# Swapping the two token blocks of every second head in the result bank of a linear-attention kernel

**Trace summary.** How to read it: one execution, slowest core, us unless ns; L and a number is a source line. 1 busy time by engine, 2 the same in 40 slices (tenths; PEclk the granted TensorE clock), 3 DMA queues, 4 the chain that set the end, 5 groups by cost and what they waited for, 6 DMA issues and landing times.

```text
span 990.7 us, 23706 instructions
## 1 busy us (share of the span) xinstructions
PE 955.2 (96%) x10696; PEld 805.2 (81%) x10696; DVE 605.2 (61%) x918; ACT 287.8 (29%) x567; POOL 52.7 (5%) x38
## 2 busy tenths in 40 slices
PE   5889988999999999999999999999999999999998
PEld 4878987878888888888888888888888888888886
DVE  6586966874886488467736996544544445445443
ACT  5545234133313522242323222221222122212211
POOL 0000000000000000000001872000000000000000
PEclk9999999999999999999999999999999999999999
DMA  5663044015103400510003332010010010000000
GB/s 165 205 186 110 3 121 133 2 48 159 49 2 106 116 34 3 166 54 34 3 2 131 109 96 80 1 44 21 1 64 1 1 64 1 32 1 1 33 0 32
DMA packets 18741, 59.75 MB, mean 60 GB/s; under 512 B 2417, under 2 KB 2673, under 8 KB 18641
## 3 DMA queue, kind: packets, MB, share of 16 engines
q1 hardware_dynamic: 18640, 58.25, 19.0%
HBM read 48.80 MB, written 9.44 MB: 59 GB/s over the span
## 4 chain that ended last, share of the span: by engine, by line
PE 83%; DVE 11%; issue 3%; ACT 2%; DMA 1%; SPq 0%; DVEq 0%; ACTq 0%
PE banks L914 36%; PE banks L899 35%; PE banks L790 6%; PE banks L837 2%; DVE pos L672 2%; DVE gh L676 2%; PE banks L818 1%; DVE gl L683 1%; PE banks L851 1%; PE banks L805 1%; DVE A L595 1%; DVE W L580 1%; PE banks L861 1%; DVE K L560 1%; DMA W<-in_w_dram 1%
## 5 line engine op out<-in xcount | busy, mean ns | idle before, releaser
L914 PE MATMUL banks<-gh,wsp 128*128 128x512 f32 (+1 forms) x1248 | 398.2, 377 | 0.6 <-DVE y2T L712 0.3
L914 PEld LDWEIGHTS banks<-gh,wsp 128*128 128x128 f32 x1248 | 230.6, 188 | 43.5 <-DVE gl L683 0.9
L914 PE MATMUL banks<-gl,wsp 128*128 128x512 f32 (+1 forms) x624 | 232.9, 373 | 0.0
L899 PE MATMUL banks<-xh_even,wsp 128*128 128x512 f32 (+1 forms) x672 | 206.3, 368 | 1.7 <-ACT xh_even L449 1.7
L899 PE MATMUL banks<-xh_odd,wsp 128*128 128x512 f32 x576 | 195.0, 393 | 0.6 <-issue 0.6
L688 DVE SCALAR_TENSOR_TENSOR pos<-pos,banks 128x512 f32<-128x512 f32 x96 | 66.0, 688 | 175.2 <-ACT pos L480 175.2
L672 DVE SCALAR_TENSOR_TENSOR pos<-neg,minus_slopes,pos 128x512 f32<-128x512 f32 (+1 forms) x112 | 86.8, 775 | 105.2 <-ACT pos L472 104.9
L480 ACT ACTIVATE pos<-banks,three 128x512 f32<-128x512 f32 x96 | 66.3, 691 | 283.9 <-PE banks L899 283.9
L899 PEld LDWEIGHTS banks<-xh_even,wsp 128*128 128x128 f32 x672 | 124.5, 193 | 21.7 <-ACT xh_even L449 2.0
L914 PEld LDWEIGHTS banks<-gl,wsp 128*128 128x128 f32 x624 | 117.6, 189 | 19.7
L899 PEld LDWEIGHTS banks<-xh_odd,wsp 128*128 128x128 f32 x576 | 108.1, 188 | 23.7 <-ACT xh_odd L449 0.8
(11 more groups left out here) (64 smaller groups left out, 656.8 us busy)
## 6 DMA issues: line engine op xcount, KB each, us to landing
stage<-in_w_dram SPq DMA_DIRECT2D x32, 384.0 KB, 3.4
K<-in_k_dram SPq DMA_DIRECT2D x12, 448.0 KB, 3.9
R<-in_r_dram SPq DMA_DIRECT2D x12, 448.0 KB, 6.3
W<-in_w_dram SPq DMA_DIRECT2D x12, 448.0 KB, 4.6
KU<-in_k_dram SPq DMA_DIRECT2D x11, 448.0 KB, 3.8
A<-in_r_dram SPq DMA_DIRECT2D x11, 448.0 KB, 5.2
V<-in_v_dram SPq DMA_DIRECT2D x12, 384.0 KB, 6.3
xin<-x_dram SPq DMA_DIRECT2D x6, 768.0 KB, 5.7
```

Source lines behind the costliest of these rows:

```text
L899: last = nc.tensor.matmul(psum[i % HR][:, 0:n], w_[a][:, k_ * 128:(k_ + 1) * 128], x_[b][:, k_, to:to + n], start=(k_ == 0 and j == 0), st ...
L914: last = nc.tensor.matmul(psum[YBANK + window][:, 0:n], w_[a][:, window * 128:(window + 1) * 128], g_[b], start=(f == 0 and j == 0), stop= ...
```

**Starting point.**

- median of 3 runs: 992.69 us (992.55 to 996.04)
- profiled execution, its own time: 992.98 us
- span of the profiled execution: 990.7 us
- TensorE busy: 955.2 us, 96%
- VectorE busy: 605.2 us, 61%
- ScalarE busy: 287.8 us, 29%
- GpSimd busy: 52.7 us, 5%

**Task.**

```python
# attention: batch 4, heads 8, seq 768, head_dim 48
for t in range(S):
    kt, vt, rt, wt = (k[:, :, t], v[:, :, t], r[:, :, t], w[:, :, t])
    cur = np.einsum('bhd,bhe->bhde', u[None] * kt, vt)
    y[:, :, t] = np.einsum('bhd,bhde->bhe', rt, state + cur)
    state = wt[:, :, :, None] * state + np.einsum('bhd,bhe->bhde', kt, vt)
# then on 3072 tokens x 384 features, d_ff 2048
h = x @ w_in;  x = (np.maximum(h, 0.0) + alpha * np.minimum(h, 0.0)) @ w_out
h = x @ w_in2; out = (h * np.clip(h + 3.0, 0.0, 6.0) / 6.0) @ w_out2
```

**Change tried.** The results of the second heads (`a` = 1) are written to the other half of the bank's partitions: rows `TB * (b ^ a)` in place of `TB * b`. So block 0 of a second head stands on partitions 64 to 127 and block 1 on 0 to 63. ScalarE puts them right on the way to `Yt`: the copy of the first heads stays one copy of 128 partitions, that of the second heads becomes two copies of 64 partitions, crossed. `yt_ready` counts three in place of two per visit, and the waits on it are counted accordingly (`emptied`, `turn_y`).

```diff
@@ copy_y
-                    for a in range(2):
-                        dst = Yt[:].rearrange("p n k i -> p n (k i)").rearrange("p n (a e) -> p n a e", a=2)[:, :, a]
-                        src = psum[pair_banks(c, x)[a]][:, 0:8 * D].rearrange("p (n e) -> p n e", n=2)
+                    for a, n, rows, to in ((0, C, 0, 0), (1, TB, TB, 0), (1, TB, 0, TB)):
+                        dst = Yt[to:to + n].rearrange("p n k i -> p n (k i)").rearrange("p n (a e) -> p n a e", a=2)[:, :, a]
+                        src = psum[pair_banks(c, x)[a]][rows:rows + n, 0:8 * D].rearrange("p (n e) -> p n e", n=2)
                         nc.scalar.copy(dst, src).then_inc(yt_ready, 1)
@@ results
                     def to(p, a, b):
-                        return psum[at[a]][TB * b:TB * (b + 1), p * D:(p + 1) * D]
+                        rows = TB * (b ^ a)
+                        return psum[at[a]][rows:rows + TB, p * D:(p + 1) * D]
@@ turn_y, and alike in emptied
-                    pe.wait_ge(yt_ready, 4 * c + 2 * (g + 1))
+                    pe.wait_ge(yt_ready, 6 * c + 3 * (g + 1))
```

More of the change, by code:

```diff
@@ L219, in emptied @@
             elif kind == "y":
-                engine.wait_ge(yt_ready, 4 * c + 2 * (g + 1))
+                engine.wait_ge(yt_ready, 6 * c + 3 * (g + 1))
             else:
```

**Effect.** The kernel now needs 0.58% less time.

The changed kernel takes 988.26 us (median of 6 runs, 986.76 to 989.44), the kernel before beside it 993.44 us (median of 6): a ratio of 0.9942, with a 95% interval from 0.9925 to 0.9959. So it became 5.2 us faster; forecast were 8.9, and 984.0 us. The 988.26 lies outside the forecast's own range (981.5 to 986) and 0.2 us inside the wide one (979.5 to 988.5). The profiled execution took 988.0 us with a span of 986.1.

The account below looks back on a forecast made before the run. TensorE was taken to bound the kernel from chunk 2 on, and to wait for other engines too in the first 160 us. Terms of -7.4, -1.1, +0.4 and -0.8 sum to -8.9 us: forecast 984.0 us, range 981.5 to 986, wide 979.5 to 988.5.

Parts of the forecast that it names:

- half the gain: Rival at L837: four quarters with shared banks run at some 22 ns, 1.6 us a visit; 988.5 us, 8%.
- L837 and L851: TensorE's bursts in y visits: using four quarters takes L837 from 2.07 to 1.15 us; L851 stays at 1.15.
- The rivals in which a shared bank holds the pace or costs more: At L837: pace stays at 2.07 us, 994.2 us in all (9%); or crossed writes collide, 4.0 us, 1017 (3%).
- Chunks 2 to 5, -7.4 us: Eight visits where TensorE is the limit and the copies are covered: 8 x -0.92 us, gained whole.
- a halt in chunks 2 to 5 as a sign that it is wrong: Stated test: a wait or halt appearing in chunks 2 to 5, where none of note was, would count against the prediction.
- The copies, +0.38 us: ScalarE's copies to Yt: a half copy costs what a whole one does, overlapping its neighbour, so +0.38 us a visit.
- Chunk 1, -1.1 us: Two visits: each burst 0.92 us shorter, the copy giving back 0.38 through waits; together -1.1 us.
- chunk 0, group 1, +0.4 us: One visit where KU's landing holds ScalarE: the shorter burst gains nothing and the third copy adds 0.4 us.
- The prologue, -0.8 us: Chunk 0, group 0: -1.8 + 0.38 = -1.4 us, discounted to -0.8 for work at the lower clock.
- the rise stays where it is: Prologue assumption: TensorE's rise from 1.2 to 2.4 GHz keeps its time, giving -0.8 us; moving along would give -1.4.
- The early part as a whole: The terms for the prologue, chunk 0, group 1 and chunk 1 taken together, ahead of chunk 2: -1.5 us.
- the early stretches fall otherwise: Rival on the halt and low clock near 70 us: both vanish, 979.5 us (12%), or halts grow, 987 (6%).

Follow-up runs that it names:

- e4: Kernel before with L837's loops turned, all records on block 0 first and then block 1, so one array quarter works at a time: 1031.47 us, 1.0359.
- e10: Kernel before with the crossing moved ahead to the scores of second heads, values loaded again with blocks swapped, ScalarE keeping two copies: 983.91 us, 0.9909.
- e7: Kernel before with ScalarE's scaling of chunk 1's keys one tile later: ratio 0.9992.
- e9: Changed kernel with chunk 1's key scaling one tile later and one half copy on VectorE in every visit but the prologue's: 987.02 us, 0.9919.
- e2: Kernel before with ScalarE's part alone: second heads copied in two copies of 64 partitions, not crossed, TensorE writing as before: 997.4 us, 1.0019.
- e1: Changed kernel with TensorE's part alone: results written crossed, ScalarE keeping two copies of 128 partitions, output blocks of second heads left swapped: 985.06 us, 0.9900.
- e5: The changed kernel unaltered, run and profiled a second time: 988.8 us, 0.9940 of the kernel before.
- e3: Changed kernel with ScalarE's scaling of chunk 1's keys one tile later, behind the copies to Yt of chunk 0, group 1: 984.61 us, 0.9892.
- e8: Changed kernel with chunk 1's key scaling one tile later and one half copy moved to VectorE: 986.32 us, 0.9916.
- e6: Changed kernel with the second of the two half copies made by VectorE: 989.29 us, 0.9940.
- e11: Kernel before with scores of second heads crossed, values reloaded swapped, and chunk 1's key scaling one tile later: 985.13 us, 0.9913.

**Why the prediction was right, and where its size was off.**

The mechanism was right, and so was its size in the part of the program where TensorE is the limit. The total came out within the wide range with luck: 988.26 is the number of the rival "half the gain" (988.5), whose mechanism (L837 at 1.6 us) the runs exclude, and the early part, where the sum went wrong, moves by more than its error from one execution to the next.

**L837 and L851.** Right in mechanism and size: 64 records in 1.15 us in chunks 1 to 5, L851 unchanged with its neighbours in one column half. That the quarter sets the pace was argued from one short burst; e4 shows it (56, 29 and 15 ns for one, two and four quarters), and e10 repeats the gain by another way of filling four. The rivals in which a shared bank holds the pace or costs more are out: the changed L839 puts two row halves in each bank with four quarters at work and loses nothing. The Trainium skill (TensorEngine Tiling (Array Packing), Restrictions and Gotchas, on PSUM pressure) says that different row tiles can't use the same bank at once. Taken as a limit on the pace, as the prediction takes it, that goes against the 1.15 us measured here.

**Chunks 2 to 5, -7.4 us.** In the first profile it measured -6.2. From one visit to the next, 12.38 us became 11.47, and the steps from chunk 2 to 3 and from 4 to 5 became 1.76 us shorter (91.25 to 89.49 and 90.97 to 89.21; forecast 1.84). What is missing is in the step from chunk 3 to 4, where 91.25 became 90.40. A halt stands there that the profile of before doesn't have, in a level of scores (the timeline of TensorE in the changed kernel, then in e7, which is the kernel before but for one scaling):

```profile
390.91 0.39 PE L790 MATMUL banks<-R,K 48*32 48x32 f32 x23 [0.60 <-issue]
```

```profile
396.82 0.39 PE L790 MATMUL banks<-R,K 48*32 48x32 f32 x23 [0.92 <-issue]
```

It is in every profile with "rest" at 755.5 to 756.0 or at 763.0, and in none of those at 754.4 (e9), 761.8 (e2) and 761.9 (before). Compared like with like, the later chunks give 761.9 - 754.4 = 7.5 us without the halt and 763.0 - 755.7 = 7.3 with it: the term was right, as far as two pairs of profiles tell (e9, at 754.4, also makes its copies otherwise). The prediction had named a halt in chunks 2 to 5 as a sign that it is wrong, and one came. But it isn't tied to the change, since e7 has it; by these differences it is worth 1.1 to 1.3 us, and the profile that the forecast was made from is one that lacks it.

**The copies, +0.38 us.** This step failed: the third copy costs 0.62. I read the length of one copy from rows with fewer partitions, which was right, and took the overlap of neighbours from copies of 128 partitions, which was not. The trace of before has the row that says so, ScalarE's four copies of 32 partitions in the prologue:

```profile
23.82 1.52 ACT L425 COPY A<-banks 32x256 f32<-32x256 f32 x4
```

Four copies of 0.36 us in 1.52: no overlap. The Trainium skill (ScalarE: Activation LUTs, What ACT_TABLE_LOAD costs) says that back-to-back ACTIVATEs overlap by some 93 ns. The copies of 128 partitions do so (0.48 us long, 0.38 apart); those of 32 and 64 do not.

**Chunk 1, -1.1 us, and chunk 0, group 1, +0.4 us.** The waits grew as the mechanism says. The first went from 1.06 to 1.68 (forecast 1.4), by the copy at 0.62. The second went from 0.24 to 2.02 (forecast 1.5): 0.24 of the surplus is the larger copy, the rest the load of `KU`, which holds ScalarE. The timeline of ScalarE after, against the earlier trace rows:

```profile
82.63 1.77 ACT L378 ACTIVATE KU<-KU,u_col 112x256 f32<-112x256 f32 x4 [3.04 <-DMA KU<-in_k_dram]
```

This scaling starts 1.32 us behind the start of `y` here (81.31), and 1.06 behind it in before (81.66). That lag sets the wait, and it varies from execution to execution: 0.27 us in e10, 1.79 in e1, 1.85 in e5. Starting from before's wait of 0.24, adding what the lag grew by, 0.92 for the shorter burst and 0.62 for a third copy gives 0.37, 1.89 and 2.57 for these three; they measured 0.37, 1.87 and 2.56. e3 takes the load out of the way and the wait is gone. The forecast took the lag as fixed.

What the sum left out is the clock. That a halt is followed by a stretch at 1.2 GHz was used in a rival only, for the halt at 70 us. Behind the long wait at chunk 0, group 1 such a stretch came in the first profile (2.02 us), not in e1 (1.87) or e5 (2.56); what decides it stays open.

**The prologue, -0.8 us.** It measured -2.4 in the first profile, and two things went otherwise than the term says. The step that failed is the discount for the clock: "the rise stays where it is". The passes of 256 columns run at 0.215 us from 33.36 to about 38.0, from 35.74 to about 40.7 before: the rise moved along with the work, which the prediction had as one end, and TensorE reaches L916 at 38.69 where it reached L914 at 41.21. The other is chance: L853 took 1.14 us there for its 32 records against 1.95 before, and the transposes 1.04 against 1.51, so the pace had gone up for a while. That isn't bound to the change, since e2 has it with L837 as before, and e10 and e8, on four quarters, have 1.95 and 1.94 at that line. The timeline of TensorE after:

```profile
27.83 1.14 PE L853 MATMUL banks<-S,R 48*64 48x48 f32 x32 [0.15 <-PE banks L839]
...
38.69 0.28 PE L916 MATMUL banks<-gh,wsp 128*128 128x256 f32 x1
```

The granted clock can't be used alone for this. Windows of before, then of the changed kernel:

```profile
35.70:40.00 4.30, 4.26 (x20) 4.29 (x21) 0.73 (x3) 3.45 (x11) 0.00 (x0) 1.00 0.84 324
```

```profile
33.40:36.00 2.60, 2.60 (x12) 2.60 (x13) 0.00 (x0) 2.60 (x9) 0.00 (x0) 0.50 1.02 384
```

The first reads 1.00 and the second 0.50, though the passes start 0.215 us apart in both. Here it is the pace that tells. Part of the gain is lost again behind the next halt.

**The early part as a whole: -1.5 forecast, +1.6 measured in the first profile, -0.1 in the second.** For the first, the difference of 3.1 us can be laid out: the larger copy at four places, +1.0; the longer halt at 69 us, 3.96 for 3.05, +0.9; two more low stretches of 3.4 us at 0.12/0.215 of the pace, +3.0; the prologue, -1.6. This is bookkeeping of one execution. The rival "the early stretches fall otherwise" was the right kind of case, in its worse form (the halt grows), which had 6%: over the 13 profiled executions without e4's, chunk 2 starts anywhere from 225.9 to 233.5 us. Four (e1, e6, e7, e11) had a halt of 3.1 to 3.8 us in the prologue's `y` burst, among them one kernel that has L837 as before. Whether the change makes that halt rarer or more frequent stays open: it would take many more profiles of each kernel.

So the sum was too large by 3.7 us. Up to 1.2 of it is a halt in chunk 3 that comes with or without the change. The rest lies ahead of chunk 2: the copy sized at 0.38 for 0.62 (e1 and e2 put the third copy's whole cost at some 4 and 2 us, where the sum had 1.5, both with intervals of some 2 us or more to either side), and low-clock stretches and halts that the sum left out. How much of these the change brings about isn't shown.

**What to carry to other kernels.**

When small products run in a burst, count the quarters of the array that the burst cycles through, not its instructions: compare its length with that of another burst of as many records in the same trace, and use the operand and result halves so that all four take turns. Put the price of straightening the results where something covers it. Before an operation is split by partitions, look in the trace for neighbours of that partition count and read the distance of their starts, not their length.

In a stretch with chains of waits, a shorter burst can make the next wait longer; look for what holds the other engine there (here the wait for a load that stood one tile too early in ScalarE's queue) and move that along with the change. And before a term of a tenth of a per cent is taken from such a stretch, profile the kernel before more than once.

**What the runs showed of the hardware that was not expected.**

- Products on 64 by 64 quarters with 48 moving columns have a pace per quarter: 56 ns between records on one (e4), 29 on two (before), 15 on four (changed), at the higher clock. On four quarters, 128 records with 32 moving columns take 2.07 us, the same 15 ns. Two row halves writing into one bank, on different partitions, cost nothing: 64 records in 1.15 us.
- Copies of 64 partitions by 384 on ScalarE start 0.50 us apart at 0.47 us each, copies of 128 partitions 0.38 us apart at 0.48.
- With bursts that stay on one quarter the clock fell to 0.50 (438 to 444 us of e4) right behind a stretch in which TensorE is busy for 6.81 of 7.00 us, and read 1.00 again from 446 to 454, with the passes behind.
- With the DMA engines at a share of 0.97 to 1.00, TensorE stood for 3.1 to 3.8 us in the prologue with no releaser in the profile, in 4 of 14 profiled executions (e1, e6, e7, e11). That it waits for its instructions is a guess from this; no run took the loads away.
- Early in a span the granted clock can read 1.00 where TensorE keeps the pace of 1.2 GHz (before: 1.00 from 35.7 to 40 us, with passes 0.215 us apart and not 0.12).
